# Weight loads ahead of the last head's reciprocals, and eighteen products with zeros, in a kernel of clustered attention and two feed-forward layers

**Profiler page.** The page is one execution under the profiler, slowest core; times in us unless marked ns, Lnnn a source line. Parts: engine busy times, 40 slices in busy tenths (PEclk is TensorE's granted clock), DMA queues, the critical chain, the costliest instruction groups (busy, mean ns, idle before and its releaser), DMA issues.

```text
span 750.5 us, 13200 instructions
## 1 busy us (share of the span) xinstructions
PE 741.2 (99%) x4374; PEld 680.6 (91%) x4374; DVE 533.3 (71%) x790; ACT 520.8 (69%) x1061; POOL 552.7 (74%) x492
## 2 busy tenths in 40 slices
PE   9999999999999899999999999999999999999998
PEld 7899999999989798999999999999898998989987
DVE  5898988988987478685567867665767764565543
ACT  5788888888887677878797787765555556454533
POOL 6446659779749799797768989767987777775740
PEclk9999999999999899999999999999999999999999
DMA  7478677678760411221211312121121223212002
GB/s 207 109 180 191 160 176 190 161 178 206 168 179 23 130 57 57 62 95 60 69 57 56 97 58 72 57 97 60 56 71 57 79 76 142 70 57 94 33 29 85
DMA packets 43475, 76.19 MB, mean 102 GB/s; under 512 B 8560, under 2 KB 14928, under 8 KB 43408
## 3 DMA queue, kind: packets, MB, share of 16 engines
q1 hardware_dynamic: 43264, 75.05, 36.0%
q10 hardware_dynamic: 144, 0.30, 0.1%
HBM read 47.64 MB, written 4.67 MB: 70 GB/s over the span
## 4 chain that ended last, share of the span: by engine, by line
PE 95%; DVE 2%; ACT 1%; issue 1%; DMA 0%; SPq 0%; POOL 0%; DVEq 0%; ACTq 0%; POOLq 0%
PE s_ps L1358 10%; PE s_ps L1360 10%; PE s_ps L1359 10%; PE o_ps L1327 9%; PE pt_ps L1307 8%; PE s_ps L1293 5%; PE s_ps L1295 4%; PE pt_ps L1414 3%; PE pt_ps L1415 3%; PE pt_ps L1413 3%; PE s_ps L1380 2%; PE s_ps L1250 2%; PE s_ps L1415 2%; PE s_ps L1414 2%; PE s_ps L1381 2%; PE s_ps L1382 2%
## 5 line engine op out<-in xcount | busy, mean ns | idle before, releaser
L646 POOL TENSOR_TENSOR a_lo<-w_in_raw,a_hi 128x512 fp32r<-128x512 f32 x96 | 124.0, 1305 | 67.3 <-ACT a_hi L909 66.7
L1358 PE MATMUL s_ps<-b_hi,a_hi 128*128 128x384 f32 x448 | 151.1, 337 | 2.4 <-ACT x L817 1.9
L1360 PE MATMUL s_ps<-b_hi,a_lo 128*128 128x384 f32 x448 | 150.6, 336 | 0.0
L1359 PE MATMUL s_ps<-b_lo,a_hi 128*128 128x384 f32 x448 | 150.5, 336 | 0.0
L1167 DVE TENSOR_TENSOR hid_lo<-hid,hid_hi 128x384 fp32r<-128x384 f32 x128 | 124.1, 989 | 2.1 <-ACT hid_hi L895 1.4
L652 POOL TENSOR_TENSOR w_out_lo<-w_out_raw,w_out_hi 128x512 fp32r<-128x512 f32 x64 | 92.1, 1439 | 36.3 <-ACT w_out_hi L918 36.1
L1071 DVE TENSOR_TENSOR p_lo<-pt_ps,p_hi 128x512 fp32r<-128x512 f32 x144 | 99.1, 688 | 20.7 <-ACT p_hi L800 16.0
L800 ACT ACTIVATE p_hi<-pt_ps 128x512 fp32r<-128x512 f32 x144 | 85.8, 596 | 30.2 <-PE pt_ps L1307 30.2
L1065 DVE TENSOR_REDUCE neg_max<-s_ps 128x1 f32<-128x768 f32 x96 | 91.1, 949 | 0.7
L1358 PEld LDWEIGHTS s_ps<-b_hi,a_hi 128*128 128x128 f32 x448 | 84.5, 189 | 4.3 <-issue 3.2
L791 ACT ACTIVATE probs<-s_ps,neg_max 128x768 f32<-128x768 f32 x96 | 86.3, 899 | 1.1 <-DVE neg_max L1065 1.1
(11 more groups left out here) (191 smaller groups left out, 1854.6 us busy)
## 6 DMA issues: line engine op xcount, KB each, us to landing
w_in_raw<-in_w_in SPq DMA_DIRECT2D x64, 256.0 KB, 3.2
w_out_raw<-in_w_out SPq DMA_DIRECT2D x64, 256.0 KB, 2.6
qk_raw<-in_qk SPq DMA_DIRECT2D x16, 384.0 KB, 3.7
v_raw<-in_v SPq DMA_DIRECT2D x16, 192.0 KB, 3.8
kb<-qk_lo SPq DMA_DIRECT2D x16, 192.0 KB, 3.0
inv_all<-inv_dram SPq DMA_DIRECT2D x16, 192.0 KB, 3.5
o_low<-o_sb SPq DMA_DIRECT2D x16, 192.0 KB, 3.2
out_y<-y_out SPq DMA_DIRECT2D x12, 256.0 KB, 2.6
```

Source lines behind the costliest of these rows:

```text
L646: pool.tensor_tensor(lo[:, 2 * part:2 * part + 2], raw[:, part % 2], hi[:, 2 * part:2 * part + 2].bitcast(f32), ALU.subtract).then_inc(a_r ...
L1358: pe.matmul(dst, a_h[:, a, d], b_h[:, b, d], start=opens and d == 0, stop=False, skip_group_check=True)
L1359: pe.matmul(dst, a_h[:, a, d], b_l[:, b, d], start=False, stop=False, skip_group_check=True)
L1360: last = pe.matmul(dst, a_l[:, a, d], b_h[:, b, d], start=False, stop=d == 1, skip_group_check=True)
```

**Old kernel.**

- time, median of 3 runs: 750.76 us (750.39 to 750.91)
- profiled execution, its own time: 752.22 us
- its span: 750.5 us
- TensorE busy: 741.2 us (99%)
- VectorE, ScalarE, GpSimd busy: 533.3, 520.8, 552.7 us
- mean granted TensorE clock: 0.993
- chain that ended last: TensorE, VectorE, ScalarE: 95%, 2%, 1%
- six transposes of 128 columns in that chain, from 235.30 us: 0.65 us

**Task.**

```python
mask = q_assign[:, :, :, None] == k_assign[:, :, None, :]      # nearest of 16 centroids
scores = np.where(mask, scale * np.matmul(q, k.transpose(0, 1, 3, 2)), -1000000000.0)
attn = np.exp(scores - np.max(scores, axis=-1, keepdims=True))
attn = attn / (np.sum(attn, axis=-1, keepdims=True) + 1e-09)
x = merge_heads(np.matmul(attn, v))                            # 2 x 8 heads, 768 x 64 each
h = x @ w_in;  x = softplus(h) @ w_out                         # 512 -> 2048 -> 512, 1536 tokens
h = x @ w_in2; out = (h * np.clip(h + 3, 0, 6) / 6) @ w_out2
```

**Patch.** SyncE issues the third step's three first loads (both halves of its `w_in`, and the first half of its `w_out`) ahead of the last head's three transfers of reciprocals and outputs, instead of behind them; the second half of its `w_out` stays behind them. TensorE gets four products of a tile of zeros ahead of the second step's third product and fourteen behind its fourth, written to a bank that is opened afresh after them. `keep_busy` is the existing helper in the functions above: `count` matmuls of 128 columns on `warm`, which is all zeros.

```diff
-            inverses_out(NH - 1)
-            inverses_in(NH - 1)
-            move_output(NH - 1)
-
-            def store(e):
...
-            for k in range(LAST_STEP):
+            def weights_of_step(k):
                 if k + 2 < LAST_STEP:
                     sp.wait_ge(a_ready, A_PARTS * (k + 1))
                     load_w_in(k + 2, 0)
                     load_w_in(k + 2, 1)
                 for q in (2 * k + 2, 2 * k + 3):
                     if q < 2 * LAST_STEP:
                         sp.wait_ge(w_out_ready, q - 1)
                         load_w_out(q)
+
+            sp.wait_ge(a_ready, A_PARTS)
+            load_w_in(2, 0)
+            load_w_in(2, 1)
+            sp.wait_ge(w_out_ready, 1)
+            load_w_out(2)
+            inverses_out(NH - 1)
+            inverses_in(NH - 1)
+            move_output(NH - 1)
+            sp.wait_ge(w_out_ready, 2)
+            load_w_out(3)
...
+            for k in range(1, LAST_STEP):
+                weights_of_step(k)
...
                 for i in range(N_PRODUCTS):
+                    if k == 1 and i == 2:
+                        keep_busy(4, pt_ps[1])
                     product(k, i)
+                    if k == 1 and i == 3:
+                        keep_busy(14, pt_ps[1])
                     if k - 1 < 2 * STEPS:
```

More of the change, by code:

```diff
@@ L472, in _ @@
                     load_qk(n + 4)
-            inverses_out(NH - 1)
-            inverses_in(NH - 1)
-            move_output(NH - 1)
-            def store(e):
-                for m in range(NT):
-                    sp.wait_ge(y_ready, NT * (e - 2) + m + 1)
-                    sp.dma_start(out_v[NT * (e - 2) + m], y_out[:, m]).then_inc(stored, 16)
-            for k in range(LAST_STEP):
+            def weights_of_step(k):
                 if k + 2 < LAST_STEP:
@@ L490, in _, with store @@
                         load_w_out(q)
+            sp.wait_ge(a_ready, A_PARTS)
[8 more added lines that the diff above has]
+            load_w_out(3)
+            def store(e):
+                for m in range(NT):
+                    sp.wait_ge(y_ready, NT * (e - 2) + m + 1)
+                    sp.dma_start(out_v[NT * (e - 2) + m], y_out[:, m]).then_inc(stored, 16)
+            for k in range(1, LAST_STEP):
+                weights_of_step(k)
                 if k == 3 * STEPS:
```

**Estimate beforehand.** TensorE, busy 99% of the span, was taken to bound the kernel; 750.8 - 2.0 (hid_lo earlier) - 1.6 (clock) - 0.2 (rest of the slow stretch) = 747.0 us, range 746.0 to 749.0.

**After the run.** The edit hardly moved the run time (-0.21%).

The changed kernel takes 748.88 us (median of 22 runs) against 750.74 us of the kernel before (22 runs): a ratio of 0.9979, 95% interval 0.9973 to 0.9985, so 1.9 us faster. About half of the forecast gain is there. The profiled execution after has a span of 747.3 us (its own time 748.99) with a granted clock of 1.00 throughout. That of before had 750.5 us, but 1.44 us of this difference arose in the heads' part, before the change acts: the first product of step 0 starts at 235.71 us before and at 234.27 after, and the first 20 us of before had a granted clock of 0.91 (1.00 after).

What follows compares the result with a forecast made beforehand.

Steps and rivals of the forecast that it cites:

- The late loads held up the seam: Between last head and second step: conversion of the third step's input weights waits 2.50 us on loads; TensorE idles 1.85 us.
- hid_lo comes 2.0 us earlier, and with it TensorE: Second step: ScalarE's copy, the soft-plus and hid_lo come 2.0 us earlier, hid_lo at about 253.7; minus 2.0 us.
- The clock stays up and gives about 1.8 us: Behind hid_lo: with no gap near 1.85 us left, the clock stays at 1.00; minus 1.6 and 0.2 us.
- What is won at the seam is won at the end: After the seam: the sum carries the 2.0, 1.6 and 0.2 us in full to the end of the kernel.
- late weights from GpSimd: Third step: TensorE comes 3.8 us earlier, GpSimd only 2.0; its weights come late, the clock drops there, all given back, 751 us.
- The last head's reciprocals behind 768 KB of weights: Last head: its inverses and moves queue behind 768 KB, but nothing needs them before the 260s.

**Why the prediction was wrong about the size of the gain.**

**The main cause.** The changed kernel is 1.9 us faster (748.88 against 750.74 us) because the third step's weights are in the buffer before ScalarE wants them. With the early loads alone the kernel took 749.22 us, ratio 0.9979, the same as the whole change; with the eighteen products alone 750.43 us, ratio 0.9996, which is no difference. It is 1.9 us and not the forecast 3.8 because TensorE was only 3.07 us ahead behind the seam, and gave 1.22 us of that back in the next two steps, where it now waits for `hid_lo`, the low part of the hidden values, which VectorE makes beside GpSimd's work.

**The late loads held up the seam: right.** The prediction said that ScalarE's conversion of the third step's weights waits for its DMA, and behind it the copy of the second step's first product. After the change the conversion waits for GpSimd's last low part (0.59 us, no DMA), and counted from the first product of step 0 the copy comes 1.94 us earlier (from 250.72 - 235.71 = 15.01 us to 247.34 - 234.27 = 13.07), 2.0 having been forecast. One reading on the way was wrong and did no harm: the prediction has SyncE giving its last transfer before the loads at 238.69 us, but between 241.34 and 245.35 us it gave four of the last head. The loads moved up by 6.7 us all the same (from 246.01 - 235.71 = 10.30 to 237.84 - 234.27 = 3.57 us), over 6 having been forecast.

**hid_lo comes 2.0 us earlier, and with it TensorE: mis-sized.** TensorE got it 1.48 us earlier (from 255.77 - 235.71 = 20.06 to 252.85 - 234.27 = 18.58 us). The last link, VectorE's pair of hid_lo, grew from 2.08 to 2.63 us. In the timelines it now runs beside GpSimd's low part of the same weights, which had ended before it until then and grew itself from 1.29 to 1.58 us. This reading of the 0.5 us is argued from the timelines alone; no run isolated it. As hid_lo came later than forecast, the fourteen products left 1.66 us idle, and not 0.6 to 1.3.

**The clock stays up and gives about 1.8 us: right at the seam, wrong in its reason.** The granted clock went from 0.56 and 0.59 to 1.00, and the four blocks of matmuls behind hid_lo took 257.15 - 252.85 = 4.30 us instead of 261.66 - 255.77 = 5.89, so 1.6 us less; 1.8 had been forecast. With 1.48 us from hid_lo this makes the 3.07 us that TensorE is ahead at the second step's fifth product. But the prediction gave the products and the shorter gap as the reason. With the loads alone the gap was 2.56 us, longer than the 1.85 us after which the clock fell before, and in the profiled execution the clock stayed at 1.00. And the 1.8 us was read from one profiled execution with a mean clock of 0.993, where most executions of the kernel before had 0.998.

**What is won at the seam is won at the end: wrong, and this is the step that failed.** The sum took 3.8 us at the seam for 3.8 us at the end and put the waits of the following steps at nothing; it allowed give-back only as late weights from GpSimd, in an unlikely case. It came by another path. TensorE, 3 us early, waits in the next two steps for hid_lo: 0.80 us in the third and 0.49 in the fourth, where it had waited 0 and 0.19 before. Of 3.07 us, 1.07 are gone after the first wait and 1.22 after the second. The shift puts VectorE's instructions beside other GpSimd instructions than before, here the sum and scaling of the last pair of heads (2.17 and 2.41 us): in the third step the pair of hid_lo took 3.17 us instead of 1.65, the value ahead of it 1.52 instead of 1.91, together 4.69 - 3.56 = 1.13 us more. So the pair started 3.45 us earlier (from 269.18 - 235.71 = 33.47 to 264.29 - 234.27 = 30.02 us) but ended only 1.93 us earlier. Before, the pair had ended at 269.18 + 1.65 = 270.83 us and TensorE wanted it at 271.06, so there were only 0.2 us of margin to take this. The lengths of the same instruction of the same shape, from 244 to 290 us, min/median/max in ns, first before:

```profile
L1167 DVE TENSOR_TENSOR hid_lo<-hid,hid_hi x12: 559/983/1143, 247.9 to 289.3; 128x384 fp32r<-128x384 f32 x12
```

then after:

```profile
L1177 DVE TENSOR_TENSOR hid_lo<-hid,hid_hi x12: 559/1037/2160, 246.4 to 285.5; 128x384 fp32r<-128x384 f32 x12
```

With GpSimd's sum and scaling cut to one column in both kernels, neither later wait is left in the changed one, TensorE's lead stays at 3.44 us through the fourth step, and the change is worth 3.0 us (750.22 to 747.22 us) instead of 1.9. So about 1.1 to 1.2 us of the gain hangs on this GpSimd work; the timed figure alone, from ten and six runs, would not carry that. That the third step's wait comes from instructions beside each other is shown by the lengths, which fall from 1.52 and 3.17 us to 0.88 and 2.20 when the GpSimd work goes; for the fourth step's wait it is argued, as all of GpSimd's later work moved as well. The Trainium skill (SBUF — State Buffer, SBUF: two separate sides) says that VectorE and GpSimd share one pair of ports, and that a VectorE instruction with two SBUF inputs or a GpSimd instruction that reads SBUF, whichever starts first, holds it to its end while the other is blocked. The traces agree with it: hid_lo has two SBUF inputs and spreads from 559 to 2160 ns; that longest one started at 264.29 us, while GpSimd's scaling ran from 263.62 to 266.03, and ended at 266.45; and VectorE's sums with one input in PSUM stay at 0.54 to 0.56 us beside the same GpSimd work.

**What the clock was worth at the end.** By the traces, less than its 1.6 us at the seam. With the eighteen products alone the clock was back at 1.00 some 3 us sooner (by the lengths of the matmuls) and TensorE 1.27 us ahead at the seam; two steps later 0.48 us was left, and the timed difference was none. A reading that fits, which no run isolated: time won on TensorE alone runs into the chain of VectorE and ScalarE in the next step, while the loads also move that chain. The timed runs do not say it alike. With the products alone the five at a mean clock of 1.000 were no faster than the five at 0.998 (medians 750.50 and 750.37 us). But of the 22 runs of the whole change, fourteen of the fifteen at 1.000 took 748.63 to 749.03 us and six of the seven below it 750.13 to 750.46, so there a fall of the clock somewhere in the execution goes with 1.5 us.

**The last head's reciprocals behind 768 KB of weights: harmless, as said.** Their reading back was issued at 242.94 - 234.27 = 8.67 us after the first product of step 0 instead of 242.75 - 235.71 = 7.04, and nothing waited for them.

**What to carry to other kernels.**

When TensorE is made earlier at one seam, look at the margin of the next wait of the same kind, not only at the seam: here hid_lo had been ready for the next step with almost no margin, and 1.2 of 3.1 us went there. Read a clock term from several executions before it goes into a sum; here the profiled one had more slow stretch than most. Price VectorE instructions with two SBUF inputs by the range that the trace shows beside GpSimd work (here 0.56 to 2.16 us for one shape), for any shift in time pairs them anew. Move the load first and time it alone; filling the idle time of TensorE is a second, separate question, and here it was worth nothing that the runs could separate from noise (748.88 against 749.22 us).

**What the runs showed of the hardware that was not expected.**

The length of one idle stretch does not tell whether the clock falls. It fell after gaps of 1.85 us (before), 1.86 us (the eighteen products alone) and 2.22 us (before, with GpSimd's sum and scaling cut), and stayed at 1.00 across one of 2.56 us (the early loads alone) and, with products ahead of it, of 1.66 us (after). The fall came only after TensorE had begun again: its matmuls of 384 columns went from 0.33 to 0.52 us some 1.1, 1.2 and 1.5 us after the end of those three gaps. The Trainium skill (TensorE: Matmul & The Clock Gate, What's actually happening) says that the hardware sets the clock by how busy the engine has been recently, between 1.2 and 2.4 GHz; the windows agree with the two levels (0.50 in the window from 252 us of the kernel before with GpSimd's work cut, shown below, 1.00 in most others, and values between). What tells these five gaps apart was not settled; it can differ between executions of one kernel, as the mean clock of a whole execution did: 0.997 to 1.000 with the loads alone, 0.993 to 1.000 in the kernel before.

```profile
250.00 0.41 PE L1363 MATMUL s_ps<-b_hi,a_hi 128*128 128x384 f32 x1 [2.22 <-ACT x L822]
...
252.00:256.00 4.00, 2.82 (x9) 2.02 (x8) 3.21 (x5) 3.14 (x7) 1.62 (x2) 0.50 0.11 40
```

Products with zeros are cheap at full clock: the four ahead of the third product take 248.06 - 247.85 = 0.21 us, 0.05 us each. They delay it by less, as it is 0.39 us behind the start of the last matmul ahead of them and 0.26 us without them.
